# Attention, top-2 experts and a gated FFN: the first expert tile gets its token list by a path of its own

**Trace summary.** How to read it: one execution, slowest core, us unless ns; L and a number is a source line. 1 busy time by engine, 2 the same in 40 slices (tenths; PEclk the granted TensorE clock), 3 DMA queues, 4 the chain that set the end, 5 groups by cost and what they waited for, 6 DMA issues and landing times.

```text
span 1118.6 us, 19559 instructions
## 1 busy us (share of the span) xinstructions
PE 1102.4 (99%) x6454; PEld 964.9 (86%) x6455; DVE 401.1 (36%) x1066; ACT 285.5 (26%) x627; POOL 477.2 (43%) x331
## 2 busy tenths in 40 slices
PE   8999799999999999999999999999999999999998
PEld 7888678888888888888888889999999999999998
DVE  6778532222222222222222242432423323323322
ACT  7887021121122112112111122221211211211212
POOL 4751366688969393938867248220100200200000
PEclk9999899999999999999999999999999999999999
DMA  9996288777434242433434314020010200200000
GB/s 297 290 291 185 89 255 270 249 248 244 131 108 146 79 141 88 131 94 129 138 107 141 95 57 132 1 86 1 19 66 0 84 0 0 84 0 0 29 1 29
DMA packets 59590, 126.81 MB, mean 113 GB/s; under 512 B 7616, under 2 KB 19584, under 8 KB 59552
## 3 DMA queue, kind: packets, MB, share of 16 engines
q0 software_dynamic: 18128, 63.71, 18.6%
q1 hardware_dynamic: 29472, 40.89, 11.1%
q10 hardware_dynamic: 11952, 21.70, 5.7%
HBM read 93.24 MB, written 33.03 MB: 113 GB/s over the span
## 4 chain that ended last, share of the span: by engine, by line
PE 96%; DVE 2%; DMA 1%; issue 1%; ACT 0%; SPq 0%; DVEq 0%; ACTq 0%
PE bank L602 15%; PE bank L603 14%; PE bank L604 14%; PE wide L733 5%; PE wide L732 5%; PE wide L734 5%; PE bank L733 4%; PE bank L732 4%; PE bank L734 4%; PE wide L766 3%; PE wide L767 3%; PE wide L768 3%; PE wide L554 3%; PE wide L672 2%; PE bank L503 2%; PE bank L768 1%
## 5 line engine op out<-in xcount | busy, mean ns | idle before, releaser
L1256 POOL TENSOR_TENSOR wts<-stage,wts 128x1024 fp32r<-128x1024 f32 x82 | 196.7, 2399 | 6.4
L1254 POOL TENSOR_TENSOR wts<-stage,cfs 128x1024 fp32r<-128x1024 f32 x82 | 156.1, 1904 | 100.3 <-PE bank L604 92.2
L1009 DVE TENSOR_TENSOR hid<-wide,hid 128x512 fp32r<-128x512 f32 x86 | 59.4, 691 | 260.5 <-ACT hid L1151 260.5
L602 PE MATMUL bank<-wts,hid 128*128 x344 | 138.2, 402 | 0.6 <-issue 0.6
L1352 POOL DMA_INDIRECT rest<-ysort,posi x36 | 34.4, 955 | 243.0 <-PE bank L715 233.3
L602 PE MATMUL bank<-wts,xin 128*128 x336 | 134.7, 401 | 1.0 <-issue 1.0
L603 PE MATMUL bank<-wts,hid 128*128 x344 | 135.4, 394 | 0.0
L604 PE MATMUL bank<-wts,hid 128*128 x344 | 134.9, 392 | 0.0
L1151 ACT CAST hid<-wide 128x512 fp32r<-128x512 f32 x86 | 50.5, 587 | 326.9 <-PE wide L672 302.5
L603 PE MATMUL bank<-wts,xin 128*128 x336 | 132.4, 394 | 0.0
L604 PE MATMUL bank<-wts,xin 128*128 x336 | 130.8, 389 | 0.0
(11 more groups left out here) (156 smaller groups left out, 1866.1 us busy)
## 6 DMA issues: line engine op xcount, KB each, us to landing
stage<-wexp POOLq DMA_DIRECT2D x64, 512.0 KB, 3.9
ysort<-rest ACTq DMA_DIRECT2D x42, 256.0 KB, 2.1
xsort<-rest SPq DMA_DIRECT2D x40, 256.0 KB, 2.4
rest<-xsort ACTq DMA_DIRECT2D x40, 256.0 KB, 2.7
stage<-wffn POOLq DMA_DIRECT2D x18, 512.0 KB, 4.0
arena<-vt SPq DMA_DIRECT2D x24, 260.0 KB, 4.3
arena<-kt SPq DMA_DIRECT2D x24, 256.0 KB, 3.5
out<-rest SPq DMA_DIRECT2D x18, 256.0 KB, 3.7
```

The source lines that it names most:

```text
L602: pe.matmul(dst, lhs[:, 0, c, :], w_hi_at, start=first, stop=False)
L1009: nc.vector.tensor_tensor(hT[:, 1, cs, :], wide[0][:, half, :].rearrange("p (c i) -> p c i", c=4), hT[:, 0, cs, :].bitcast(F32), ALU.subtr ...
L1254: nc.gpsimd.tensor_tensor(hi, stage[u][:], cvec(K_ONE, 1).to_broadcast([P, CH]), ALU.mult).then_inc(w_hi, 1)
L1256: nc.gpsimd.tensor_tensor(lo, stage[u][:], hi.bitcast(F32), ALU.subtract).then_inc(w_lo, 1)
```

**Starting point.**

- time, median of 3 runs: 1121.18 us (1120.88 to 1122.02)
- profiled execution: its own time: 1120.8 us
- profiled execution: span of the trace: 1118.6 us
- PE busy: 1102.4 us (99%)
- DVE busy: 401.1 us (36%)
- ACT busy: 285.5 us (26%)
- POOL busy: 477.2 us (43%)
- the chain that ended last, by engine: PE 96%, DVE 2%, DMA 1%, issue 1%

**Reference program.**

```python
# windowed / dilated attention: 4 x 8 heads x 576 x 64 -> x: (2304, 512)
logits = x @ w_gate; scale = log1p(exp(x @ w_noise))
noisy = logits + scale * noise               # 2304 tokens, 8 experts
top2 = the two largest of each row; top2_w = softmax over the two
for e in range(8):
    out[tokens of e] += top2_w * (relu(x[tokens of e] @ w1[e]) @ w2[e])   # 512 -> 1024 -> 512
y = (silu(out @ w_gate2) * (out @ w_val)) @ w_out                         # 512 -> 1536 -> 512
```

**Patch.** A second, short path makes the token list of tile 0 alone. A token belongs to expert 0's list if fewer than two other experts beat it, so DVE finds `zero_member` with three operations, without the top-2 search. PE counts ranks within expert 0, DVE makes the one-hot tensor `zero_bone`, and 18 matmuls of one column give the 128 tokens of tile 0; the columns of the first three batches are done in two lumps, the early one inside the attention loop. `ids[:, 0:1]` releases POOL's first gather (`z_index`). The ranks of all experts follow; then the position arithmetic, `aval`, `bone` and the 36 matmuls are interleaved on DVE and PE with layer 1 of tile 0. POOL's order becomes: gather 0, weight pieces 3, 4 and 5 of expert 1, then (once `r_index` has come) gathers 1, 2 and 3, piece 6, gathers 4 and 5, piece 7, and the gathers up to 26. PE's order becomes: layer 1 of tile 0, `all_ids`, six of the eight chunks of layer 2 of tile 0, transposes and layer 1 of tile 1, the last two chunks. The new buffers lie in room of the arena that is free by then.

```diff
+            def zero_ranks(n):
+                pe.matmul(ps_zero_rank[:, 0:n], cbf[:, C_ABOVE:C_ABOVE + P], zero_member[:, 0:n], start=True, stop=True)
+                pe.matmul(ps_zero_total[:, 0:n], cbf[:, C_ONE:C_ONE + P], zero_member[:, 0:n],
+                          start=True, stop=True).then_inc(z_ranks, 1)
+            def zero_ids(lo, hi):
+                for i in range(lo, hi):
+                    mm = pe.matmul(ps_zero_ids, zero_bone[:, :, i], zero_token[:, i:i + 1], start=(i == 0), stop=(i == TT - 1))
+                return mm
...
                 if isinstance(t, int) and t == TILES + 1:
                     pe.wait_ge(r_const, 64)
                     pe.wait_ge(rowmax, 2 * TILES)
+                    pe.wait_ge(z_members, 1)
+                    zero_ranks(EARLY)
                     keep_warm(4, bank[1])
                 if exists(t - 2):
                     pe.wait_ge(normed, t - 1)
...
-            keep_warm(24, bank[2])
+            pe.wait_ge(z_onehot, 1)
+            zero_ids(0, EARLY)
+            keep_warm(8, bank[2])
+            pe.wait_ge(z_members, 2)
+            zero_ranks(TT)
+            keep_warm(8, bank[2])
+            pe.wait_ge(z_onehot, 2)
+            zero_ids(EARLY, TT).then_inc(z_ids, 1)
+            keep_warm(20, bank[2])
             pe.wait_ge(r_members, 2)
             for dst, c in ((bank[0], C_ABOVE), (bank[1], C_ONE)):
                 for k in range(2):
                     mm = pe.matmul(dst[:, 0:E * TT].rearrange("p (e i) -> p i e", e=E), cbf[:, c:c + P], ohs[:, k],
                                    start=(k == 0), stop=(k == 1))
             mm.then_inc(r_ranks, 1)
-            keep_warm(24, bank[3])
-            for n, s in enumerate(SLOT_ORDER):
-                if n in SLOT_STARTS:
-                    pe.wait_ge(r_onehot, SLOT_STARTS.index(n) + 1)
-                mm = pe.matmul(bank[2][:, 0:MT], bone[:, :, s], aval[:, :, s], start=(n == 0), stop=(n == 2 * TT - 1))
-            mm.then_inc(r_ids, 1)
-            keep_warm(26, wide[1][:, 0, :])
+            keep_warm(14, bank[2])
+            def all_ids():
+                for n, s in enumerate(SLOT_ORDER):
+                    if n in SLOT_STARTS:
+                        pe.wait_ge(r_onehot, SLOT_STARTS.index(n) + 1)
+                    mm = pe.matmul(ps_ids, bone[:, :, s], aval[:, :, s], start=(n == 0), stop=(n == 2 * TT - 1))
+                mm.then_inc(r_ids, 1)
             ps_h = [bank[0], bank[1]]
@@ -626,6 +670,7 @@
             def layer1_first():
                 pe.wait_ge(w_lo, EW // CH)
+                pe.wait_ge(r_rows, 1)
                 pe.wait_ge(m_xhi, 1)
                 for j in range(2):
                     a = [ROOM + c * F + j * 512 for c in range(DC)]
...
+                        turn_h(0, 0, first=True)
                     for c in range(DC):
                         mm = pe.matmul(ps_h[j][:], xT_first[:, 1, c, :], wslice(a[c]), start=False, stop=(c == DC - 1))
                     mm.then_inc(m_h, 1)
-                    if j == 0:
-                        turn_x(1)
+            def layer1_second():
+                before = pe.value_load(tile_before[0:1, 1:2], min_val=0, max_val=E - 1)
+                slot = pe.value_load(tile_slot[0:1, 1:2], min_val=0, max_val=1)
+                pe.wait_ge(w_lo, (EW // CH) * before + F * D // (P * CH))
+                pe.wait_ge(m_xhi, 2)
+                for j in range(2):
+                    pe.wait_ge(m_relu, 1 + j)
+                    a = [slot * (2 * EW) + (ROOM + c * F + j * 512) for c in range(DC)]
+                    for c in range(DC):
+                        pe.matmul(ps_h[j][:], xT[:, 0, c, :], wslice(a[c]), start=(c == 0), stop=False)
+                        pe.matmul(ps_h[j][:], xT[:, 0, c, :], wslice(a[c] + EW), start=False, stop=False)
+                    pe.wait_ge(m_xlo, 2)
+                    for c in range(DC):
+                        mm = pe.matmul(ps_h[j][:], xT[:, 1, c, :], wslice(a[c]), start=False, stop=(c == DC - 1))
+                    mm.then_inc(m_h, 1)
+            def layer2_first(lo, hi):
+                for c in range(lo, hi):
+                    pe.wait_ge(m_hlo, 1 + 2 * c // HC)
+                    a = ROOM + D * F // P + c * D
+                    mm = split3(ps_y[:], hT, c, wslice(a), wslice(a + EW), c == 0, c == HC - 1)
+                return mm
             def layer1(t):
                 before = pe.value_load(tile_before[0:1, bass.ds(t, 1)], min_val=0, max_val=E - 1)
...
@@ -683,19 +753,19 @@
                 layer2(t - 1, 1, slot)
                 turn_h(t, 1)
-            pe.wait_ge(r_tables, 1)
...
             pe.wait_ge(eye_copied, 1)
             turn_x(0, first=True)
-            keep_warm(4, wide[1][:, 0, :])
+            keep_warm(4, wide[1][:, 1, :])
             layer1_first()
-            turn_h(0, 0, first=True)
-            layer1(1)
+            all_ids()
             turn_h(0, 1, first=True)
-            slot = pe.value_load(tile_slot[0:1, 0:1], min_val=0, max_val=1)
-            layer2(0, 0, slot, first=True)
+            layer2_first(0, 6)
+            turn_x(1)
+            pe.wait_ge(r_tables, 1)
+            layer1_second()
             turn_h(1, 0)
             turn_x(2)
-            layer2(0, 1, slot)
+            layer2_first(6, HC).then_inc(m_y, 1)
             turn_h(1, 1)
             with pe.Fori(2, MT - 1) as t:
                 expert_step(t)
...
                 n = part.stop - part.start
-                pick(nl, part, 1)
+                pick_value(nl, part, 1)
+                pick_index(part, 1)
                 link(nc.vector.tensor_tensor(oh1[:, part], cand[:, part], wide_of(small[:, 1, part], n), ALU.is_equal))
-            def second_best(part):
-                n = part.stop - part.start
+            def second_value(part):
                 link(nc.vector.scalar_tensor_tensor(out=nl2[:, part], in0=oh1[:, part], scalar=-3.0e38, in1=nl[:, part],
                                                     op0=ALU.mult, op1=ALU.add))
-                pick(nl2, part, 3)
+                pick_value(nl2, part, 3)
+            def second_best(part):
+                n = part.stop - part.start
+                pick_index(part, 3)
                 nc.vector.tensor_tensor(oh2[:, part], cand[:, part], wide_of(small[:, 3, part], n),
                                         ALU.is_equal).then_inc(r_members, 1)
+            def zero_members(part, k):
+                n = part.stop - part.start
+                better = eq[:, part, 0:E - 1]
+                link(nc.vector.tensor_tensor(better, nl[:, part, 1:E], nl[:, part, 0:1].to_broadcast([P, n, E - 1]), ALU.is_gt))
+                link(nc.vector.tensor_reduce(small[:, 6, part], better, AX.X, ALU.add))
+                nc.vector.tensor_scalar(zero_member[:, part], small[:, 6, part], 1.5, None, ALU.is_lt).then_inc(z_members, 1)
+                dve.wait_ge(z_members, k)
+                link(nc.vector.tensor_tensor(zero_token[:, part], zero_member[:, part],
+                                             chs[:, H_TOK + part.start:H_TOK + part.stop], ALU.mult))
+            def zero_onehot(part, k):
+                n = part.stop - part.start
+                dve.wait_ge(z_ranks, k)
+                link(nc.vector.tensor_tensor_scan(small[:, 7, 0:part.stop], rvec(R_RESET, part.stop), ps_zero_total[:, 0:part.stop],
+                                                  0.0, ALU.mult, ALU.add))
+                link(nc.vector.tensor_tensor(zero_row[:, part], small[:, 7, part], ps_zero_rank[:, part], ALU.add))
+                S = [P, P, n]
+                nc.vector.tensor_tensor(zero_bone[:, :, part], zero_row[:, part].unsqueeze(1).to_broadcast(S),
+                                        count[:, :, part], ALU.is_equal).then_inc(z_onehot, 1)
             early_columns, late_columns = slice(0, EARLY), slice(EARLY, TT)
...
@@ -873,10 +974,15 @@
                 if t == TILES - 1:
                     dve.wait_ge(x_turned, TILES - 2)
                     nc.vector.tensor_copy(xT_sb, ps_xt[:, 0:DC * QT].rearrange("p (c i) -> p c i", c=DC)).then_inc(x_copied, 1)
-                if t == TILES:
-                    second_best(early_columns)
+                if t == XB:
                     dve.wait_ge(const_in, 16)
                     nc.vector.tensor_copy(ident_r[:], ident).then_inc(eye_copied, 1)
+                if t == TILES:
+                    zero_members(early_columns, 1)
+                    second_value(early_columns)
+                if t == TILES + 1:
+                    dve.wait_ge(count_in, 16)
+                    zero_onehot(early_columns, 1)
                 if exists(t - 1):
                     dve.wait_ge(pv, 2 * t)
...
             add_late()
+            second_best(early_columns)
             dve.wait_ge(r_soft, 4)
             noisy(late_columns)
+            zero_members(late_columns, 2)
+            zero_onehot(late_columns, 2)
             best(late_columns)
+            dve.wait_ge(z_ids, 1)
```

(119 more changed lines are left out.)

**Predicted.** Between attention and experts PE waits for one serial chain: DVE's sort, token list, gather. An undisturbed gain of 3.7 us less 7 us of delay loses about 3.3 us: 1124.2 us, range 1118.0 to 1127.5.

**Outcome.** New time over old: 1.0174, so slower.

The changed kernel took 1141.31 us (1139.99 to 1141.64) against 1121.03 us in the same comparison: ratio 1.0174, 95% interval 1.0163 to 1.0186, 20.3 us slower. The profiled execution took 1139.99 us, its span is 1138.2 us, 19.6 us more than before.

What follows compares the result with a forecast made beforehand.

Steps and rivals of the forecast that it cites:

- the mechanism that it named: Start of the experts: POOL's three weight pieces hold up DVE's two-input SBUF operations, some 8 to 10 us net.
- the sum's silent step: Behind the first tiles: the forecast gave no term for any change there, only a 3.3 us loss at the experts' start.
- the one from the hold to the loss: Start of the experts: 8 to 10 us net hold puts gather 1's use seven us late; 3.7 less 7 loses 3.3.
- the hold itself: DVE's list work beside POOL's pieces: most of POOL's six operations, 13 us, delay DVE, some 8 to 10 us net.
- Gather 0 at 118.9: POOL's first gather, after the short list path: starts at 118.9 us of the span, ten us earlier.
- The list at about 143, gather 1 at 143.3, its first use at 147.2: Held-up chain to tile 1: list at 143 instead of 133 us, use seven us behind the undisturbed case.
- The loss of 3.3 us at the start of the experts: Between attention and experts: undisturbed gain 3.7 us less 7 us of later gather 1 use.
- The gain of 3.7 us if nothing disturbs: Layer 2 of tile 0 done before layer 1 of tile 1 at 141: about 3.7 us gained, 1117.5 us.
- The strongest other side: DVE's small operations slip between POOL's, list ready before the pieces end: 1117.5 us; faster by over 0.2% got 0.23.
- The 4.1 us of layer 2: Before layer 1 of tile 1: 18 matmuls of layer 2 at 0.23 us are already done, 4.1 us.
- 141 for 140.3: Layer 1 of tile 1: starts at 141 us of the span undisturbed, against 140.3 in the kernel before.
- gather 1 at 143.3 instead of 136: POOL's second gather: 143.3 us with DVE held up, no earlier than 136 undisturbed (120 + 16).

**Why the prediction was wrong.**

The prediction was 1124.2 us, slower by 3.2 us; the changed kernel took 1141.3 us, slower by 20.3 us. The direction was right and the mechanism that it named was there. But about half of the loss has a cause for which the prediction had no term, and the other half came out at more than twice its size. In the profiles 9.45 of the 19.6 us are lost by the fifth expert tile (tile 4), 6.6 more in the other tiles and 3.6 in the FFN.

**Main cause 1: the addresses of `xin` and `hid`, about 10 us.** The change allocates three small buffers ahead of the tensors that PE reads beside the weights, and these move up by 192 bytes. The 512-column matmuls of the experts then follow each other every 233.2 ns and not every 229.9 ns, with PE never idle and at the full granted clock; the FFN takes 3.5 us more. The kernel before with 192 unused bytes at that place, and nothing else, took 1131.8 us, 8.8 us more than without; with the bytes placed so that `xin` and `hid` alone moved, 1131.4 us, 9.1 us more. The changed kernel with 64 bytes more, a shift of 256, took 1131.0 us, 10.3 us less. What fails is the sum's silent step that everything behind the first tiles runs as before: it put this term at nothing and gave no reason. No view of the trace before shows it; the sizes of the new buffers were the only sign. Why PE is slower at these starts is not settled: which of `xin` and `hid` it is, and what conflicts with what, was not tried.

**Main cause 2: POOL's pieces hold DVE up, about 8 us net, where the prediction had 3.3.** POOL now converts three weight pieces, two operations on 128x1024 elements each, while DVE still works out the token list of all tiles; before, POOL was idle then. With the addresses out of the way the changed kernel was still 8.0 us slower than the kernel before. The step that failed here is the one from the hold to the loss; the hold itself was sized well. PE, left standing by DVE, lost its clock as well, so that the list came 2.9 us later than forecast, and behind the list the same hold struck once more, 1.5 us. The prediction said that most of POOL's six operations, 13 us, hold DVE up, for 8 to 10 us net. Six DVE operations beside them, on 8 to 288 elements a row, took 1.0 to 2.9 us each, 12.4 us together, and 1.7 us together when POOL was idle: 10.7 us. The Trainium skill (SBUF — State Buffer, "Who interferes with whom") says that a DVE operation with two inputs in SBUF and a POOL operation that reads SBUF contend for a port that is locked by one at a time; the traces agree: a scan of 8 elements took 1.91 us beside POOL, and 0.17 us with POOL idle. A cast of 36 elements, with one input, was held as well (1.73 us against 0.18); the same section counts casts and scalar operations among those that can contend, under conditions that were not looked at here. With POOL's pieces moved behind the list, the time from gather 0 to gather 1 fell from 26.9 to 14.5 us and the kernel from 1131.0 to 1124.6 us, although that order loses 5.3 us at another place.

The terms, one by one:

- Gather 0 at 118.9: measured 118.38. Right.
- The list at about 143, gather 1 at 143.3, its first use at 147.2: measured 145.9, 146.18, 150.05. Short by 2.9 us. PE stood 5.13 us behind DVE in layer 1 of tile 0, its granted clock was 0.50 from 136 to 141 us, and eight of these matmuls ran 0.43 us apart: 1.2 GHz and no longer 2.4, a cost that the sum had left out.
- The loss of 3.3 us at the start of the experts: measured 9.45 us at tile 4. The late gather explains 2.9 of the missing 6.1. Another 1.5 us is the same hold once more: right behind the list two DVE operations on 18 elements (the gate weights) met POOL's next piece, took 2.50 and 2.10 us instead of 0.15 and 0.18, and layer 1 of tile 1 waited 1.50 us for what DVE does next. The wider spacing gives about 0.4 us over the some 150 matmuls up to there (232.4 ns for 230.0). The other 1.4 us were not taken apart.
- The gain of 3.7 us if nothing disturbs was not kept in any run. That it exists is only estimated: with the pieces behind the list tile 4 was reached at 174.04 us against 174.56 before, although the attention's last copy by DVE began 2.4 us later in that profile (114.63 against 112.25), so some 3 us are there. In that order POOL starts its pieces 5.7 us later than the kernel before, its weights of expert 2 came at 271.49 instead of 267.74 us, and PE waited 3.67 us.
- The strongest other side, that DVE's small operations slip in between POOL's: they did not. DVE got on by about one such operation for each of POOL's.
- The sum is rounded towards a small loss. The 4.1 us of layer 2 that are done earlier, less the 0.7 us by which layer 1 of tile 1 comes later (141 for 140.3), give 3.4 and not 3.7; gather 1 at 143.3 instead of 136 is 7.3 us and not 7. By its own terms the loss is 3.9 us and the time 1125.1. That matters little beside the 17 us that are missing.

**What to carry to other kernels.**

Before work is laid beside another engine's work, ask what the two engines share: eight small DVE operations beside POOL's big ones took 1.0 to 2.9 us each, where they take 0.15 to 0.65 us when POOL converts nothing. Where a new buffer moves tensors that PE reads all the time, compare the spacing of the same matmuls before and after, and pad to the old start before judging the change: three buffers of 36 bytes cost about 10 us here, and the idea could bring 3.7. And an earlier start of the first tile counts only if the tile behind it comes earlier, too: the first gather moved forward by 10.5 us, the second back by 16.

**What was not expected of the hardware.**

- The start of the tensors that PE reads, moved in steps of 64 bytes, changes the spacing of matmuls by 1.4 to 1.9%: 229.9, 229.4, 233.7 and 233.2 ns for shifts of 0, 64, 128 and 192 bytes, and 229.9 ns again at 256. That it repeats every 256 bytes rests on the one pair 0 and 256.
- In the FFN, where `xin` is the moving operand (384 columns) and the weights are stationary in gate and value, only the shift of 192 costs anything: 453.8 us against 449.6 to 450.2. The same address is not the same cost in each role.
- 64 unused bytes in the kernel before made it 4.1 us faster by the medians (1118.18 against 1122.30 us; ratio 0.9977, interval 0.9960 to 0.9993). The spacing, 0.5 ns less, explains only part of it; the rest is open.
